# Attention with clustered keys and two feed-forward layers on one core: ranks and scaled probabilities change places on GpSimd

## The chip, the cores and the metric

The kernel runs on one core of one Trainium2 chip. The metric is the time on the device in microseconds (us) of the whole kernel, as the median of several executions. The engines are TensorE (PE in the rows, its weight loads PEld), VectorE (DVE), ScalarE (ACT), GpSimd (POOL) and SyncE (SP), which here only starts DMAs.

## What is computed

Sixteen heads (2 batches of 8), each with 768 rows of 64 numbers for q, k and v, and 16 centroids a head. Every q and k row belongs to the centroid with which it has the largest product; attention is allowed only between rows of the same cluster. Two feed-forward layers on 1536 tokens follow.

```python
q_assign = np.argmax(np.einsum('bhsd,hcd->bhsc', q_n, c_n), axis=-1)
k_assign = np.argmax(np.einsum('bhsd,hcd->bhsc', k_n, c_n), axis=-1)
mask = q_assign[:, :, :, None] == k_assign[:, :, None, :]
scores = np.where(mask, scale * np.matmul(q, k.transpose(0, 1, 3, 2)), -1000000000.0)
attn = np.exp(scores - np.max(scores, axis=-1, keepdims=True))
attn = attn / (np.sum(attn, axis=-1, keepdims=True) + 1e-09)
x = np.matmul(attn, v)  # then x @ w_in, a rational function, @ w_out
# then x @ w_in2, h - tanh(h), @ w_out2
```

## The kernel before, in words

Each engine has a program of its own, written out by hand; within it the instructions run in the written order, and semaphores tie the programs together. Numbers are kept as a high and a low part, so that most products take several matmuls.

The attention stage works on tiles of 128 query rows, six a head and 96 in all, numbered k. In every program the loop over k issues what belongs to step k, and r = k modulo 6 says where in its head a tile stands. For a tile the work goes round the engines:

- TensorE makes the scores of tile k + 4 (`score_tile`, L966), VectorE takes their row maximum (`row_max`, L775), ScalarE their exponentials with the row sum (`exp_tile`, L550, tile k + 3), VectorE the inverse of the sum for two tiles at a time at even k (`row_inverse`, L781 and L782, tiles k + 2 and k + 3), and GpSimd scales the two tiles with it (`scale_probs`, L407).
- TensorE turns the scaled tile k round (`transpose_probs`, L979, six matmuls), ScalarE copies it as the high part (L557), VectorE makes the low part (`pt_low`, L788, two halves), and TensorE multiplies with v (`values`, L996).

Beside this runs the preparation of a coming head g. GpSimd splits its q, k and v into two parts (L416, L424 and L433, each with an L407 ahead of it), and TensorE turns them round (L945). TensorE makes the similarities with the centroids at r = 5 (`unit` SIM, L929), and VectorE reads them (`read_sim`, L737) and takes the maximum of each row at r = 0 (`read_top`, L743). Then the one-hot pattern is made: GpSimd turns the similarities into ranks so that a tie has one winner (`rank_hot`, L439, L441 and L442, step r = 2), VectorE takes the largest rank (`read_top2`, L748) and compares with it (`finish_hot`, L755, L757 and L758). TensorE turns the pattern round at r = 5 (`unit` HOT, L935), ScalarE copies it, and SyncE spreads it with six DMAs into the operand of the scores of head g.

What sets the order at that place: TensorE's program has for each step the transposes of tile k, then a unit that is due (HOT at r = 5), then the scores of tile k + 4, then the values of earlier tiles, then SIM. Heads 0 and 1 get their pattern in another way; `rank_hot` runs for heads 2 to 15. VectorE's comparison waits for the ranks (`hot_ranked`), and TensorE's HOT unit for both halves of the comparison (`hot_done`):

```python
                elif u == HOT:
                    pe.wait_ge(hot_done, 2 * (g + 1))
```

After the attention stage (about 290 us) come the two feed-forward layers, in which TensorE works almost without a pause.

Of the kernel before, what the change touches and what calls it, by code (L numbers as in the profile page):

```python
# [5 lines left out]
def clustered_attention_then_two_ffns(  # L6
# [31 lines left out]
    HEADS = B * H  # L38
    PAIRS = HEADS // 2
    HALVES = 2 * HEADS  # L40
    T = S // P
# [36 lines left out]
    with ctx:  # L78
# [150 lines left out]
        def prepared(g, u):  # L229

            return unit_order.index((g, u)) + 1
# [165 lines left out]
        def _(pool):  # L397
            chain = [0]

            def link(ins):  # L400

                chain[0] += 1
                ins.then_inc(pool_chain, 1)
                pool.wait_ge(pool_chain, chain[0])

            def hi_of(dst, src, factor=1.0):
                return pool.tensor_scalar(dst, src, factor, 1.0, ALU.mult, ALU.mult)  # L407

            def split_q(g):

                pool.wait_ge(q_in[g % 2], 16 * (g // 2 + 1))
                if g > 0:
                    pool.wait_ge(prep_done, prepared(g - 1, Q1))
                src = raw_q[g % 2][:, :].rearrange("p (t d) -> p t d", t=T)
                link(hi_of(nq[:, :, 0:D].bitcast(F32R), src))
                pool.tensor_tensor(nq[:, :, D:2 * D], src, nq[:, :, 0:D], ALU.subtract).then_inc(q_split, 1)  # L416

            def split_k(g):

                pool.wait_ge(k_in[g % 2], 16 * (g // 2 + 1))  # L420
                pool.wait_ge(prep_done, prepared(g - 1, K1))
                src = raw_k[g % 2][:, :].rearrange("p (t d) -> p t d", t=T)
                link(hi_of(nk[:, :, D:2 * D].bitcast(F32R), src))
                pool.tensor_tensor(nk[:, :, 0:D], src, nk[:, :, D:2 * D], ALU.subtract).then_inc(k_split, 1)  # L424

            def split_v(g):

                pool.wait_ge(v_in, 16 * (g + 1))
                if g >= 2:
                    pool.wait_ge(pv_done, 2 * (g - 2) + 2)  # L430
                src = raw_v[:, :].rearrange("p (t d) -> p t d", t=T)
                link(hi_of(v2[g % 2][:, :, 0:D], src))
                pool.tensor_tensor(v2[g % 2][:, :, D:2 * D], src, v2[g % 2][:, :, 0:D].bitcast(F32),  # L433
                                   ALU.subtract).then_inc(v_split, 1)

            def rank_hot(g):

                pool.wait_ge(top_done, g - FIRST + 1)
                link(pool.tensor_tensor(hot[:, :, :], sim[:, :, :],  # L439
                                        top[:, :].unsqueeze(2).broadcast_to([P, 2 * T, C]), ALU.subtract))  # L440
                link(pool.tensor_scalar(hot[:, :, :], hot[:, :, :], HUGE, -2.0 * C, ALU.mult, ALU.max))  # L441
                pool.tensor_tensor(hot[:, :, :], hot[:, :, :], rank[:, :].unsqueeze(1).broadcast_to([P, 2 * T, C]),  # L442
                                   ALU.add).then_inc(hot_ranked, 1)

            def scale_probs(m):
                pool.wait_ge(rinv_done, m + 1)
                hi_of(probs[m % PROBS][:, :], probs[m % PROBS][:, :], rinv[:, m % 12:m % 12 + 1]).then_inc(probs_scaled, 1)

            def x_low(pair, half):
                cols = x_cols(pair, half)  # L450
                pool.wait_ge(x_hi_done, 2 * pair + half + 1)
                pool.tensor_tensor(x_lo[:, cols], xf[half][:, :], x_hi[:, cols].bitcast(F32),  # L452
                                   ALU.subtract).then_inc(x_lo_done, 1)

            def split_weights(c):
                pool.wait_ge(w_hi_done, c + 1)
                pool.tensor_tensor(w_lo[c % NF][:, :], w_raw[c % NF][:, :], w_hi[c % NF][:, :].bitcast(F32),
                                   ALU.subtract).then_inc(w_lo_done, 1)
# [16 lines left out]
            for k in range(TILES):  # L475
                r = k % T
                if r == 0 and 3 <= (k + 18) // T < HEADS:
                    split_q((k + 18) // T)
                if r == 1 and 3 <= (k + 17) // T < HEADS:
                    split_k((k + 17) // T)  # L480
                if r == 2 and 2 <= (k + 10) // T < HEADS:
                    rank_hot((k + 10) // T)
                if r == 3 and 1 <= (k + 3) // T < HEADS:
                    split_v((k + 3) // T)
                if r == 5:
                    s = (k - 11) // T
                    if s >= 1 and s % 2 == 1:
                        x_low(s // 2, 0)
                        x_low(s // 2, 1)
                if k in POOL_CHUNK_AT:  # L490
                    split_weights(POOL_CHUNK_AT[k])
                if k % 2 == 0 and k + 2 < TILES:
                    scale_probs(k + 2)
                    scale_probs(k + 3)

            def g_low(n):
                pool.wait_ge(g_hi_done, n + 1)
                pool.tensor_tensor(g_lo[n % 2][:, :], f_t[n % 2][:, :], g_hi[n % 2][:, :].bitcast(F32),  # L498
                                   ALU.subtract).then_inc(g_lo_done, 1)
# [191 lines left out]
        def _(dve):  # L691
            chain = [0]

            def link(ins):

                chain[0] += 1
                ins.then_inc(dve_chain, 1)
                dve.wait_ge(dve_chain, chain[0])
# [46 lines left out]
            def read_top2(g):  # L745

                dve.wait_ge(hot_ranked, g - FIRST + 1)
                link(dve.reduce_max(top2[:, :], hot[:, :, :], AX.X))  # L748

            def finish_hot(g):  # L750

                if g > 0:
                    dve.wait_ge(prep_done, prepared(g - 1, HOT))
                q_nat, k_nat = (hot_nat[:, i, :].rearrange("p (t c) -> p t c", t=T) for i in range(2))
                link(dve.tensor_tensor(k_nat, hot[:, T:2 * T, :],  # L755
                                       top2[:, T:2 * T].unsqueeze(2).broadcast_to([P, T, C]), ALU.not_equal))
                dve.tensor_scalar(hot_nat[:, 1, :], hot_nat[:, 1, :], -BIG, None, ALU.mult).then_inc(hot_done, 1)  # L757
                dve.tensor_tensor(q_nat, hot[:, 0:T, :], top2[:, 0:T].unsqueeze(2).broadcast_to([P, T, C]),  # L758
                                  ALU.is_equal).then_inc(hot_done, 1)
# [31 lines left out]
            def add_halves(hh):  # L791

                s, half = divmod(hh, 2)
                rows = slice(D * (s % 2), D * (s % 2) + D)
                dve.wait_ge(part_done, hh + 1)
                if s % 2 == 0 and s >= 2:
                    dve.wait_ge(x_lo_done, 2 * (s // 2 - 1) + half + 1)
                dve.tensor_tensor(xf[half][rows, :], pv_ps[rows, 0:HALF], pv_part[rows, :],
                                  ALU.add).then_inc(xf_done, 1)
# [63 lines left out]
            for k in range(TILES):  # L863
                r = k % T
                if k % HT == 0 and k >= T:
                    add_halves(k // HT - 2)
                pt_low(k, 0)
                if r == 0 and 2 <= (k + 12) // T < HEADS:
                    read_top((k + 12) // T)
                pt_low(k, 1)  # L870
                if r == 3 and 2 <= (k + 9) // T < HEADS:
                    read_top2((k + 9) // T)
                if k + LOOK < TILES:
                    row_max(k + LOOK)
                if r == 3 and 2 <= (k + 9) // T < HEADS:
                    finish_hot((k + 9) // T)
                if k % 2 == 0 and k + 2 < TILES:
                    row_inverse(k + 2, 2)
                if r == 5 and 2 <= (k + 13) // T < HEADS:
                    read_sim((k + 13) // T)  # L880
                if k == 8:
                    dve.wait_ge(coef_in, 32)
                    dve.tensor_scalar(coef[:, 0:4], coef_raw[:, 0:4], -1.0, None, ALU.mult).then_inc(cent_dve, 1)
                    dve.tensor_copy(coef[:, 4:5], coef_raw[:, 4:5]).then_inc(cent_dve, 1)
                    dve.memset(coef[:, 6:7], 1.0 + 1e-6).then_inc(cent_dve, 1)
                if k == TILES - 2:
                    dve.wait_ge(cent_act, 4)
                    dve.wait_ge(cent_dve, 3)
                    tile1(0)
# [224 lines left out]
```

## Time and profile before

| | |
|---|---|
| median of 3 runs | 821.11 us (820.96 to 825.21) |
| profiled execution, its own time | 823.63 us |
| its span | 821.8 us |
| busy: TensorE, weight loads | 96%, 83% |
| busy: VectorE, ScalarE, GpSimd | 64%, 61%, 43% |
| chain that ended last | TensorE 55%, GpSimd 20%, VectorE 13% |
| 64.42 to 243 us: TensorE, VectorE, GpSimd busy | 173.82, 160.62, 139.60 of 178.58 us |

The span is the time between the first and the last instruction in the trace of one execution, and the execution's own time has a little around it. In the rows, a start and a duration are in us from the start of the span; what stands in brackets at a row's end is how long the engine was idle before it and what ended that. A row with x2 or x6 merges instructions that follow each other; its duration is from the start of the first to the end of the last.

### The profile page before, as it was taken

The page shows a single profiled execution, that of the slowest core. Times are in us where ns is not written, and L with a number is a line of the kernel's source. Part 1 is how long each engine was busy: PE and PEld are TensorE (multiplying, and loading weights), DVE is VectorE, ACT ScalarE, POOL GpSimd, SP SyncE. Part 2 cuts the span into 40 slices and gives each one's busy share as a digit, 9 for nine tenths or more (in the row PEclk, how much of TensorE's full clock was granted, in tenths as well). Part 3 has the DMA queues.
Part 4 walks back from the last instruction along what each step waited for, and adds up shares of the span by engine and source line. Part 5 has one row for each costly group of instructions (what it writes and reads, how often), then busy time and mean ns, then how long its engine had stood idle before and what let it go on. Part 6 is the DMA issues. An engine that isn't in the chain of part 4 may idle for free.

```text
span 821.8 us, 11654 instructions
## 1 busy us (share of the span) xinstructions
PE 791.9 (96%) x4066; PEld 680.3 (83%) x4066; DVE 526.7 (64%) x910; ACT 501.5 (61%) x954; POOL 353.0 (43%) x377
## 2 busy tenths in 40 slices
PE   5899999999999899999999999999999999999998
PEld 5789998989898787888788888888888888888886
DVE  4599889898988879999977787995311211111111
ACT  3578788888888877878776777777422222222222
POOL 5467787877877723213222222226622222222222
PEclk7699999999999999999999999999999999999999
DMA  4723323332330205200000011115100100001001
GB/s 129 188 72 76 85 73 83 85 77 72 83 74 19 68 11 154 77 0 1 1 0 1 1 51 52 52 52 170 35 1 1 51 1 1 0 9 44 1 0 52
DMA packets 39082, 41.17 MB, mean 50 GB/s; under 512 B 4720, under 2 KB 30320, under 8 KB 39024
## 3 DMA queue, kind: packets, MB, share of 16 engines
q1 hardware_dynamic: 39024, 40.42, 17.5%
q8 instruction: 33, 0.54, 0.3%
q14 instruction: 25, 0.20, 0.1%
HBM read 26.25 MB, written 3.15 MB: 36 GB/s over the span
## 4 chain that ended last, share of the span: by engine, by line
PE 55%; POOL 20%; DVE 13%; issue 6%; ACT 3%; SPq 2%; DMA 1%; POOLq 0%; DVEq 0%; ACTq 0%
PE y_ps L1060 27%; PE h_ps L1039 25%; POOL probs L407 9%; DVE f_bc L841 2%; DVE f_t L860 2%; DVE w_lo L815 2%; DVE f_bc L858 2%; POOL nq L416 2%; DVE f_a L854 2%; POOL v L433 1%; POOL nk L424 1%; POOL hot L441 1%; POOL x_lo L452 1%; DVE f_t L846 1%; POOL hot L442 1%
## 5 line engine op out<-in xcount | busy, mean ns | idle before, releaser
L498 POOL TENSOR_TENSOR g_lo<-f_t,g_hi 128x512 fp32r<-128x512 f32 x96 | 125.1, 1303 | 377.7 <-ACT g_hi L594 377.7
L897 DVE TENSOR_TENSOR f_t<-h_ps,f_a 128x512 f32<-128x512 f32 x48 | 33.2, 691 | 203.4 <-ACT f_a L673 203.4
L1039 PE MATMUL h_ps<-x_hi,w_hi 128*128 128x512 f32 x384 | 149.5, 389 | 1.3 <-DVE w_lo L815 1.3
L1039 PE MATMUL h_ps<-x_lo,w_hi 128*128 128x512 f32 x384 | 149.5, 389 | 0.0
L1039 PE MATMUL h_ps<-x_hi,w_lo 128*128 128x512 f32 x384 | 149.4, 389 | 0.0
L594 ACT ACTIVATE g_hi<-f_t 128x512 fp32r<-128x512 f32 x96 | 60.8, 633 | 138.8 <-PE y_ps L1060 123.4
L407 POOL TENSOR_SCALAR probs<-probs,rinv 128x768 f32<-128x768 f32 x96 | 86.3, 911 | 69.2 <-DVE rinv L782 65.9
L557 ACT ACTIVATE pt_hi<-pt_ps 128x384 fp32r<-128x384 f32 x192 | 85.3, 492 | 48.3 <-PE pt_ps L979 47.1
L788 DVE TENSOR_TENSOR pt_lo<-pt_ps,pt_hi 128x384 fp32r<-128x384 f32 x192 | 98.5, 547 | 13.8 <-ACT pt_hi L557 13.1
L775 DVE TENSOR_REDUCE nmax<-s_ps 128x1 f32<-128x768 f32 x96 | 91.0, 948 | 7.4 <-PE s_ps L966 6.5
L979 PE MATMUL pt_ps<-ident,probs 128*128 128x128 f32 x576 | 85.1, 283 | 6.7 <-POOL probs L407 5.6
L550 ACT ACTIVATE probs<-s_ps,nmax 128x768 f32<-128x768 f32 x96 | 87.1, 907 | 2.4 <-DVE nmax L775 2.4
L1039 PEld LDWEIGHTS h_ps<-x_hi,w_hi 128*128 128x128 f32 x384 | 72.0, 188 | 16.6 <-DVE w_lo L815 1.8
L1039 PEld LDWEIGHTS h_ps<-x_lo,w_hi 128*128 128x128 f32 x384 | 72.1, 188 | 15.0
L1039 PEld LDWEIGHTS h_ps<-x_hi,w_lo 128*128 128x128 f32 x384 | 72.1, 188 | 14.9
L979 PEld LDWEIGHTS pt_ps<-ident,probs 128*128 128x128 f32 x576 | 67.4, 144 | 19.1 <-POOL probs L407 13.3
L673 ACT ACTIVATE f_a<-h_ps 128x512 f32<-128x512 f32 x48 | 28.7, 598 | 83.8 <-PE h_ps L1039 83.2
L1060 PE MATMUL y_ps<-g_hi,w_hi 128*128 128x512 f32 x192 | 75.2, 392 | 1.1 <-DVE x_lo L821 1.0
L1060 PE MATMUL y_ps<-g_lo,w_hi 128*128 128x512 f32 x192 | 74.8, 390 | 0.0
L1060 PE MATMUL y_ps<-g_hi,w_lo 128*128 128x512 f32 x192 | 74.8, 389 | 0.0
L1060 PE MATMUL y_ps<-w_hi,g_hi 128*128 128x512 f32 x192 | 74.7, 389 | 0.0
L1060 PE MATMUL y_ps<-w_lo,g_hi 128*128 128x512 f32 x192 | 74.7, 389 | 0.0
(122 smaller groups left out, 1571.7 us busy)
## 6 DMA issues: line engine op xcount, KB each, us to landing
w_raw<-in_moe_w_in_dram SPq DMA_DIRECT2D x32, 256.0 KB, 2.9
w_raw<-in_moe_w_out_dram SPq DMA_DIRECT2D x32, 256.0 KB, 3.7
ka<-qk_b SPq DMA_DIRECT2D x32, 192.0 KB, 3.0
raw_q<-in_q_dram SPq DMA_DIRECT2D x16, 192.0 KB, 2.6
raw_k<-in_k_dram SPq DMA_DIRECT2D x16, 192.0 KB, 2.9
raw_v<-in_v_dram SPq DMA_DIRECT2D x16, 192.0 KB, 3.1
qk_b<-qa SPq DMA_DIRECT2D x16, 192.0 KB, 2.7
out_dram<-f_bc SPq DMA_DIRECT2D x12, 256.0 KB, 2.1
```

The lines of the kernel that those rows point to most:

```text
L407: return pool.tensor_scalar(dst, src, factor, 1.0, ALU.mult, ALU.mult)
L498: pool.tensor_tensor(g_lo[n % 2][:, :], f_t[n % 2][:, :], g_hi[n % 2][:, :].bitcast(F32), ALU.subtract).then_inc(g_lo_done, 1)
L550: act.activation(probs[m % PROBS][:, :].rearrange("p (a c) -> p a c", a=2), s_ps[m % 2][:, :, 0:HALF], ACT.Exp, bias=nmax[:, m % 12:m % 12 ...
L557: act.activation(pt_hi[k // HT % 2][:, HT * h:HT * h + HT, tq * P:(tq + 1) * P], pt_ps[h][:, 0:HALF].rearrange("p (c q) -> p c q", c=HT), ...
L594: act.activation(g_hi[n % 2][:, :], f_t[n % 2][:, :], ACT.Copy).then_inc(g_hi_done, 1)
L673: act.activation(f_a[n % 2][:, :], h_ps[n % 4][:, :], ACT.Tanh).then_inc(tanh_done, 1)
L775: dve.tensor_reduce(nmax[:, m % 12:m % 12 + 1], s_ps[m % 2][:, :, 0:HALF], AX.XY, ALU.max, negate=True).then_inc(max_done, 1)
L788: dve.tensor_tensor(pt_lo[k // HT % 2][at], pt_ps[h][:, 0:HALF].rearrange("p (c q) -> p c q", c=HT), pt_hi[k // HT % 2][at].bitcast(F32), ...
L897: dve.tensor_tensor(f_t[n % 2][:, :], h_ps[n % 4][:, :], f_a[n % 2][:, :], ALU.subtract).then_inc(g_done, 1)
L979: last = pe.transpose(pt_ps[h][:, i * P:(i + 1) * P], probs[k % PROBS][:, c * P:(c + 1) * P], ident[:, :])
L1039: last = pe.matmul(h_ps[n % 4][:, :], w[f][:, ws], x[:, cols], start=(kt == 0 and i == 0), stop=(kt == KT - 1 and i == 2))
L1060: last = pe.matmul(y_ps[m][:, :], weights, moving, start=(f == 0 and i == 0), stop=(f == NF - 1 and i == 2))
```

## The change

GpSimd issues `rank_hot` after the two `scale_probs` of step r = 2 instead of ahead of them. VectorE issues `read_top2` and `finish_hot` in step r = 4 instead of r = 3, for the same head. Nothing else changes, and the programs of TensorE, ScalarE and SyncE are the same instruction for instruction.

```diff
@@ GpSimd's loop over k @@
-                if r == 2 and 2 <= (k + 10) // T < HEADS:
-                    rank_hot((k + 10) // T)
                 if r == 3 and 1 <= (k + 3) // T < HEADS:
                     split_v((k + 3) // T)
...
                 if k % 2 == 0 and k + 2 < TILES:
                     scale_probs(k + 2)
                     scale_probs(k + 3)
+                if r == 2 and 2 <= (k + 10) // T < HEADS:
+                    rank_hot((k + 10) // T)
@@ VectorE's loop over k @@
                 pt_low(k, 1)
-                if r == 3 and 2 <= (k + 9) // T < HEADS:
-                    read_top2((k + 9) // T)
+                if r == 4 and 2 <= (k + 8) // T < HEADS:
+                    read_top2((k + 8) // T)
                 if k + LOOK < TILES:
                     row_max(k + LOOK)
-                if r == 3 and 2 <= (k + 9) // T < HEADS:
-                    finish_hot((k + 9) // T)
+                if r == 4 and 2 <= (k + 8) // T < HEADS:
+                    finish_hot((k + 8) // T)
```

GpSimd, around step r = 2 of one head, before:

```order
L424 TENSOR_TENSOR nk<-raw_k,nk 128x6x64
L439 TENSOR_TENSOR hot<-sim,top 128x192
L441 TENSOR_SCALAR hot<-hot 128x192
L442 TENSOR_TENSOR hot<-hot,rank 128x192
L407 TENSOR_SCALAR probs<-probs,rinv 128x768 x2
L407 TENSOR_SCALAR v_0<-raw_v 128x6x64
L433 TENSOR_TENSOR v_0<-raw_v,v_0 128x6x64
```

The same place on GpSimd after the change:

```order
L424 TENSOR_TENSOR nk<-raw_k,nk 128x6x64
L407 TENSOR_SCALAR probs<-probs,rinv 128x768 x2
L439 TENSOR_TENSOR hot<-sim,top 128x192
L441 TENSOR_SCALAR hot<-hot 128x192
L442 TENSOR_TENSOR hot<-hot,rank 128x192
L407 TENSOR_SCALAR v_0<-raw_v 128x6x64
L433 TENSOR_TENSOR v_0<-raw_v,v_0 128x6x64
```

The three instructions of the ranks have gone behind the two scalings, and stand directly ahead of the split of v. (`hot` holds the ranks, `probs` a tile of probabilities, `rinv` the inverse of its row sums, `v_0` the split v.)

VectorE, from step r = 3 to the inverse in step r = 4, before:

```order
L788 TENSOR_TENSOR pt_lo<-pt_ps,pt_hi 128x3x128 x2
L748 TENSOR_REDUCE top<-hot 128x12
L775 TENSOR_REDUCE nmax<-s_ps 128x1
L755 TENSOR_TENSOR hot_nat<-hot,top 128x96
L757 TENSOR_SCALAR hot_nat<-hot_nat 128x96
L758 TENSOR_TENSOR hot_nat<-hot,top 128x96
L788 TENSOR_TENSOR pt_lo<-pt_ps,pt_hi 128x3x128 x2
L775 TENSOR_REDUCE nmax<-s_ps 128x1
L781 TENSOR_SCALAR rsum_e<-rsum 128x2
L782 RECIPROCAL rinv<-rsum_e 128x2
```

The same place on VectorE after the change:

```order
L788 TENSOR_TENSOR pt_lo<-pt_ps,pt_hi 128x3x128 x2
L775 TENSOR_REDUCE nmax<-s_ps 128x1
L788 TENSOR_TENSOR pt_lo<-pt_ps,pt_hi 128x3x128 x2
L748 TENSOR_REDUCE top<-hot 128x12
L775 TENSOR_REDUCE nmax<-s_ps 128x1
L755 TENSOR_TENSOR hot_nat<-hot,top 128x96
L757 TENSOR_SCALAR hot_nat<-hot_nat 128x96
L758 TENSOR_TENSOR hot_nat<-hot,top 128x96
L781 TENSOR_SCALAR rsum_e<-rsum 128x2
L782 RECIPROCAL rinv<-rsum_e 128x2
```

L748, L755, L757 and L758 have gone behind the L788 pair of tile r = 4. They stand now around the row maximum of that step and ahead of its inverse.

## Rows read from the trace of the kernel before

**Rows 1.** The page, busy time of each engine with its share of the span.

```profile
PE 791.9 (96%) x4066; PEld 680.3 (83%) x4066; DVE 526.7 (64%) x910; ACT 501.5 (61%) x954; POOL 353.0 (43%) x377
```

**Rows 2.** Waits, 64.4 to 260 us: who waited for whom, total us, times, longest.

```profile
PEld pt_ps L979 <- POOL probs L407: 10.6, 19, 1.1
...
DVE sim L737 <- PE pr_ps L929: 8.5, 12, 0.7
...
PEld pr_ps L945 <- issue: 1.9, 5, 0.4
```

**Rows 3.** Timeline of the weight loads, 206 to 211 us: start, duration, engine.

```profile
206.37 0.19 PEld L996 LDWEIGHTS pv_ps<-pt_lo,v 128*128 128x128 f32 x1
207.32 0.64 PEld L979 LDWEIGHTS pt_ps<-ident,probs 128*128 128x128 f32 x6 [0.77 <-POOL probs L407]
207.93 0.36 PEld L945 LDWEIGHTS pr_ps<-ident,nk 128*128 128x128 f32 x3
...
209.59 0.75 PEld L979 LDWEIGHTS pt_ps<-ident,probs 128*128 128x128 f32 x6
210.32 0.24 PEld L935 LDWEIGHTS pr_ps<-ident,hot_nat 128*96 128x96 f32 x2
```

**Rows 4.** Timeline of GpSimd, 204 to 213 us.

```profile
204.24 0.51 POOL L439 TENSOR_TENSOR hot<-sim,top 128x192 f32<-128x192 f32 x1
...
206.36 1.79 POOL L407 TENSOR_SCALAR probs<-probs,rinv 128x768 f32<-128x768 f32 x2
...
211.10 1.79 POOL L407 TENSOR_SCALAR probs<-probs,rinv 128x768 f32<-128x768 f32 x2 [1.35 <-DVE rinv L782]
```

**Rows 5.** Timeline of VectorE, 205 to 211 us.

```profile
205.04 0.17 DVE L782 RECIPROCAL rinv<-rsum_e 128x2 f32<-128x2 f32 x1
...
206.77 0.34 DVE L748 TENSOR_REDUCE top<-hot 128x12 f32<-128x192 f32 x1
...
208.02 0.25 DVE L755 TENSOR_TENSOR hot_nat<-hot,top 128x96 f32<-128x96 f32 x1
208.30 0.41 DVE L757 TENSOR_SCALAR hot_nat<-hot_nat 128x96 f32<-128x96 f32 x1
208.62 0.24 DVE L758 TENSOR_TENSOR hot_nat<-hot,top 128x96 f32<-128x96 f32 x1
...
210.84 0.17 DVE L782 RECIPROCAL rinv<-rsum_e 128x2 f32<-128x2 f32 x1
```

**Rows 6.** Timeline of the next head, 221 to 227 us.

```profile
221.49 0.17 DVE L782 RECIPROCAL rinv<-rsum_e 128x2 f32<-128x2 f32 x1
...
223.49 0.64 PEld L979 LDWEIGHTS pt_ps<-ident,probs 128*128 128x128 f32 x6 [0.56 <-POOL probs L407]
...
226.49 0.24 PEld L935 LDWEIGHTS pr_ps<-ident,hot_nat 128*96 128x96 f32 x2
```

**Rows 7.** Timeline of ScalarE, the copy of tile r = 4.

```profile
207.91 0.87 ACT L557 ACTIVATE pt_hi<-pt_ps 128x384 fp32r<-128x384 f32 x2 [0.66 <-PE pt_ps L979]
```

**Rows 8.** Timeline of the first head with ranks, 44.5 to 46 us.

```profile
44.66 1.01 POOL L433 TENSOR_TENSOR v<-raw_v,v 128x384 fp32r<-128x384 f32 x1
44.80 0.99 DVE L755 TENSOR_TENSOR hot_nat<-hot,top 128x96 f32<-128x96 f32 x1
...
45.82 0.21 DVE L757 TENSOR_SCALAR hot_nat<-hot_nat 128x96 f32<-128x96 f32 x1
```

**Rows 9.** Timeline of the last head with ranks, 253.5 to 262 us.

```profile
253.93 0.17 DVE L782 RECIPROCAL rinv<-rsum_e 128x2 f32<-128x2 f32 x1
...
255.10 0.19 PEld L996 LDWEIGHTS pv_ps<-pt_hi,v 128*128 128x128 f32 x1 [1.18 <-issue]
...
256.84 0.64 PEld L979 LDWEIGHTS pt_ps<-ident,probs 128*128 128x128 f32 x6 [1.09 <-POOL probs L407]
...
261.08 0.24 PEld L935 LDWEIGHTS pr_ps<-ident,hot_nat 128*96 128x96 f32 x2
```

**Rows 10.** Stretch 258 to 259 us: length, busy time of PE, PEld, DVE, ACT, POOL, then PEclk.

```profile
258.00:259.00 1.00, 1.00 (x5) 1.00 (x4) 1.00 (x4) 1.00 (x2) 0.92 (x2) 0.50 0.00 0
```

## The prediction

> **What bounds the kernel now.** I read the page first, then the list of waits for the steady stretch of the attention stage, then the timelines of GpSimd, VectorE and the weight loads of TensorE for one head. TensorE is busy for 96% of the span [rows 1], VectorE for 64% and GpSimd for 43%. So the change can only matter where TensorE waits for the other two, and all of it lies in the attention stage, since neither moved step is issued later.
>
> The unit of the argument is one head: six tiles, called steps r = 0 to 5 by k modulo 6. In the steady stretch the weight loads of TensorE wait 10.6 us in 19 places for scaled probabilities [rows 2]. The largest share is one wait a head, at r = 4: the timeline has a load at 206.56 (206.37 and 0.19) and the next at 207.32, after a wait of 0.77 us for GpSimd [rows 3]. GpSimd's timeline shows why: the ranks start at 204.24, the scaling of tiles r = 4 and 5 at 206.36, directly behind them [rows 4]. The factor had been there since 205.21 (205.04 and 0.17, [rows 5]). That wait is what the change can take away. The second thing to see is that the step that turns the hot pattern round on TensorE (L935, at 210.32, [rows 3]) waits for nothing today: VectorE had finished its input at 208.86 (208.62 and 0.24, [rows 5]), 1.46 us earlier. That slack is what the change spends.
>
> **The change part by part.** Nothing is added or removed: in each of 14 heads three GpSimd instructions go behind two others, and four VectorE instructions go one step later. No DMA moves in any program.
>
> *Step 1, the scaling goes first.* A scaling starts 0.09 us after its factor (reciprocal ends 211.01 by the same 0.17, scaling starts 211.10, [rows 4]; its reciprocal stood at 210.84, [rows 5]). So it starts at 205.30 in place of 206.36. One scaling takes 0.91, TensorE follows 0.05 later (206.36 + 0.91 + 0.05 = 207.32, [rows 3, 4]), so tile r = 4 is ready at 206.26, before TensorE wants it at 206.56. The 0.77 us wait goes. After a wait the six loads take 0.61 us (207.32 to 207.93), without one 0.73 (209.59 to 210.32, [rows 3]), so the real gain is 0.65 us. In every second head the wait is 0.56 [rows 6] and the gain 0.44.
>
> *Step 2, the ranks go later.* They start when two scalings are through, 205.30 + 1.79 = 207.09, and take 2.10 (204.24 to 206.36, [rows 4]). They are ready at 209.19 and VectorE can read them at 209.27. Queued behind them on GpSimd is the split of v, which then ends near 210.8; the scaling after it could not start before 211.1 even today [rows 4], so this costs nothing. If that cover of about 1 us were gone, each 0.1 us would delay tile r = 0 of the next head by as much.
>
> *Step 3, VectorE compares at r = 4.* VectorE reaches the comparison earlier than the ranks: ScalarE's copy of tile 4 stood at 207.91 [rows 7] and comes 0.6 us earlier, a first L788 can run behind its first half of 0.5, and two L788 take 1.0, so that with the old comparison out of the way at r = 3 they end near 208.8. It waits some 0.4 us for the ranks, with the row maximum, the inverse and the next L788 queued behind it. From there I take the old spacings: L748 to L755 1.25 with the row maximum between them, L755 to L758 0.60, and 0.24 for L758 [rows 5]. 209.27 + 2.09 = 211.36, and 0.07 to reach TensorE: 211.43.
>
> *Step 4, TensorE waits at the turning step.* The PE order is unchanged. It reaches L935 at 210.32 − 0.65 = 209.67 and can start at 211.43. It stands for 1.76 us with the scores of tile k + 4, the values of r = 5 and the similarities queued behind. Against today that is +1.11 us a head. In the other kind of head the reciprocal ends at 221.66; 221.75 + 1.79 + 2.10 + 0.08 + 2.09 + 0.07 = 227.88 against 226.49 [rows 6]: +1.39 us.
>
> *Does the delay stay?* Yes, as far as I can see. VectorE waits for TensorE in every head before it reads the similarities (8.5 us in 12 heads, [rows 2]), and what feeds the next head comes after that point. GpSimd and VectorE are only 0.7 to 0.9 us later there, TensorE 1.1 to 1.4, so nothing else stops it, and nothing before that point lets it catch up. One thing is given back: TensorE's five waits of up to 0.4 us before the q units [rows 2], where GpSimd was late, should go partly; I take 0.2 us each, 1.0 us.
>
> *The port between the two engines.* L755 took 0.99 us in the first such head, where GpSimd's L433 ran from 44.66 to 45.67, and 0.25 at 208.02; L757 took 0.21 there and 0.41 at 208.30 [rows 5, 8]. In the new place L755 starts at 210.51 against an L433 that ends near 210.8, so it ends at about 210.92 in place of 210.76; but L757 then has the port to itself and gives 0.19 back. I cost the pair at nothing; if L757 stays at 0.41, it is 0.16 a head, 2 us in all. The Trainium skill, SBUF — State Buffer, section Who interferes with whom, states that a VectorE instruction with two SBUF inputs contends with a GpSimd instruction that reads SBUF, and that the later one fully blocks. Both rows agree with it; by that rule alone, without the relief of L757, the sum would be 2 us higher.
>
> *First and last head.* In the first, the scaling waits for its factor anyway, so nothing is gained there; the same spacings give about +1.0 us. In the last head, TensorE is slow today and reaches L935 only at 261.08; from the reciprocal at 253.93 the new chain gives 254.19 + 6.13 = 260.32 [rows 9]: −0.75 us.
>
> *Sum.* 7 heads × 1.11 + 5 × 1.39 + 1.0 − 0.75 = 15.0, less 1.0 for the q units: +14 us. The profiled execution took 823.63 us with a span of 821.8, so it would take 837.6. It lies 2.5 us above the median of the runs, 821.11; against that the forecast is **835 us**.
>
> *Bounds of the unknown wait.* No row shows L935 waiting in the steady state. From below: if the ranks cost VectorE no wait at all, its own work from 208.8 still ends at 210.9, +0.65 us a head, about +8 us. From above: 1.4 us plus 0.16 for the port in 13 heads, +20 us. I take the value between, because its parts are spacings of the same head. The likeliest case alone spans 829 to 841 us.
>
> **The rivals.** *Faster.* The scaling gain stays and the turning step is not late. This needs the comparison finished by 209.6, that is 1.7 us less than the chain of steps 2 and 3. Then 0.65 × 7 + 0.44 × 5 and some 2 us in the last head are gained: 9 us, 812 us. For it speaks that the wait of 0.77 us is real; against it that 2.09 us of the row maximum and the comparison lie on VectorE between its L788 and the end, whenever the ranks come. Chance 0.05. The tipping point to slower is a turning step that comes more than 0.65 us behind TensorE.
>
> *No difference.* The wait only changes place: 0.65 us lost at L935 for 0.65 gained at the scaling; it needs a chain 1.1 us shorter. That the edit moves nothing is excluded by the instruction order. Together 0.04, at 821 us.
>
> *TensorE's clock falls.* It is granted 0.50, which is 1.2 GHz, at 258 to 259 [rows 10], after two waits of 1.18 and 1.09 us that lie close together [rows 9], 2.27 us in all. The new wait, 1.76 us in one kind of head and 1.39 + 0.44 = 1.83 in the other, is not far below. From the first load of r = 4 to L935 that stretch took 4.24 us (256.84 to 261.08) against 3.00 (207.32 to 210.32): 1.24 us each time. In 13 heads it is 16 us more, 851 us. The Trainium skill, TensorE: Matmul & The Clock Gate, section A second HAM failure mode: psum-queue depth-cycling, says that short idle pauses between groups of matmuls, frequent enough, make the clock go back and forth; by that rule this rival is the outcome. That the waits of today, up to 0.77 us a head, leave the clock alone speaks against it. Chance 0.16 for the fall in many heads.
>
> *The forecast*: 0.75.
>
> **How the numbers follow.** The likeliest case gives 835 and its own 829 to 841. With 0.91 of the chance at 829 or above, the range begins at 829; above, it takes in the clock rival to 851. A measurement of this kernel tells 0.5%, 4.1 us, from no change. Faster by more: 0.05; within it: 0.04; slower: 0.91.
>
> **What would show it.** In the changed profile: the wait of L979 for GpSimd at r = 4 gone (step 1); L439 right behind two scalings (step 2); L748 with a wait of about 0.4 us and L758 ending 2.1 us after L748 starts (step 3); TensorE waiting 1.6 to 1.9 us at L935 for L758 in 12 heads, and each head 1.0 to 1.4 us longer than today (step 4); a granted clock of 1.00 throughout the steady stretch. I am wrong if L935 waits less than 0.7 us, if the next heads catch up, or if 0.50 stands in the clock after L935.

## The result

The changed kernel takes 836.27 us (median of 4 runs, 835.64 to 838.45) against 822.37 us (820.96 to 825.21) for the kernel before in runs on the same chip: ratio 1.0169 [1.0133, 1.0206]. The forecast was 835 us in a range of 829 to 851, slower. Its profiled execution took 835.96 us with a span of 834.2, 12.4 us more than the span before.

The page of the changed kernel: the busy time of the engines has hardly moved against [rows 1].

```profile
PE 792.5 (95%) x4066; PEld 681.5 (82%) x4066; DVE 528.2 (63%) x910; ACT 502.8 (60%) x954; POOL 353.1 (42%) x377
```

So the 12.4 us are waiting. The list of waits of the changed kernel, 64.4 to 275 us (columns as in [rows 2]), names it:

```profile
PEld pr_ps L935 <- issue: 22.1, 13, 1.8
PE pr_ps L935 <- DVE hot_nat L758: 19.4, 13, 1.6
...
DVE sim L737 <- PE pr_ps L929: 11.9, 12, 1.0
...
DVE top L748 <- POOL hot L442: 5.0, 12, 0.5
PEld pt_ps L979 <- POOL probs L407: 3.3, 12, 0.6
```

TensorE now waits 13 times, 1.7 us each, for VectorE's comparison. Its wait for the scaled probabilities has gone from 10.6 us in 19 places [rows 2] to 3.3 in 12. Below is one head of the changed kernel, the same kind as the one of [rows 3 to 5]. The weight loads of TensorE:

```profile
216.72 0.75 PEld L979 LDWEIGHTS pt_ps<-ident,probs 128*128 128x128 f32 x6
...
219.13 0.75 PEld L979 LDWEIGHTS pt_ps<-ident,probs 128*128 128x128 f32 x6
221.59 0.17 PEld L935 LDWEIGHTS pr_ps<-ident,hot_nat 128*96 128x96 f32 x2 [1.72 <-issue]
```

GpSimd, whose ranks stand behind the two scalings:

```profile
215.47 1.81 POOL L407 TENSOR_SCALAR probs<-probs,rinv 128x768 f32<-128x768 f32 x2 [1.02 <-DVE rinv L782]
217.23 0.53 POOL L439 TENSOR_TENSOR hot<-sim,top 128x192 f32<-128x192 f32 x1
...
218.79 0.60 POOL L442 TENSOR_TENSOR hot<-hot,rank 128x192 f32<-128x192 f32 x1
...
219.96 1.00 POOL L433 TENSOR_TENSOR v<-raw_v,v 128x384 fp32r<-128x384 f32 x1
```

VectorE, from the factor of r = 4 to the comparison:

```profile
215.20 0.17 DVE L782 RECIPROCAL rinv<-rsum_e 128x2 f32<-128x2 f32 x1
...
219.42 0.35 DVE L748 TENSOR_REDUCE top<-hot 128x12 f32<-128x192 f32 x1 [0.45 <-POOL hot L442]
219.85 0.96 DVE L775 TENSOR_REDUCE nmax<-s_ps 128x1 f32<-128x768 f32 x1
220.73 0.34 DVE L755 TENSOR_TENSOR hot_nat<-hot,top 128x96 f32<-128x96 f32 x1
221.10 0.21 DVE L757 TENSOR_SCALAR hot_nat<-hot_nat 128x96 f32<-128x96 f32 x1
221.23 0.25 DVE L758 TENSOR_TENSOR hot_nat<-hot,top 128x96 f32<-128x96 f32 x1
```

From the factor to L935 it is now 6.39 us (215.20 to 221.59), before it was 5.28 (205.04 to 210.32, [rows 3, 5]): +1.11. From one L935 to the next the trace of before has 16.17 to 16.20 and 16.37 to 16.41 us in turn, the changed one 17.19 to 17.21 and 17.39 to 17.42: about +1.02 in each of 12 periods, 12.2 us. The first L935 of the row comes 1.1 us later (48.56 for 47.46), and the last gap is 0.84 shorter (17.36 for 18.20). That adds up to 12.5 us, the whole difference of the spans; from the last L935 to the end both take about 560.7 us.

### The profile page after: what moved, and what is told of

Its sections match the earlier page's. It is cut to its first block, busy times and chain, and to the rows that moved or that the text cites. A ratio compares the mean times of both kernels' runs of the same rounds, so it can differ in the third digit from the quotient of the medians.

```text
span 834.2 us, 11654 instructions
## 1 busy us (share of the span) xinstructions
PE 792.5 (95%) x4066; PEld 681.5 (82%) x4066; DVE 528.2 (63%) x910; ACT 502.8 (60%) x954; POOL 353.1 (42%) x377
## 4 chain that ended last, share of the span: by engine, by line
PE 66%; DVE 19%; POOL 7%; ACT 4%; issue 2%; DMA 1%; SPq 1%; DVEq 0%; POOLq 0%
PE y_ps L1060 26%; PE h_ps L1039 25%; PE s_ps L966 4%; DVE nmax L775 4%; PE pv_ps L996 4%; POOL probs L407 3%; PE pt_ps L979 3%; PE pr_ps L929 2%; DVE pt_lo L788 2%; DVE f_bc L841 2%; DVE f_t L860 2%; DVE w_lo L815 2%; DVE f_bc L858 2%; DVE f_a L854 1%; POOL hot L441 1%
## 5 line engine op out<-in xcount | busy, mean ns | idle before, releaser
L407 POOL TENSOR_SCALAR probs<-probs,rinv 128x768 f32<-128x768 f32 x96 | 86.4, 912 | 79.7 <-DVE rinv L782 79.7
L788 DVE TENSOR_TENSOR pt_lo<-pt_ps,pt_hi 128x384 fp32r<-128x384 f32 x192 | 98.8, 550 | 13.9 <-ACT pt_hi L557 12.6
L979 PE MATMUL pt_ps<-ident,probs 128*128 128x128 f32 x576 | 83.5, 280 | 1.2 <-DVE pt_lo L788 0.7
L979 PEld LDWEIGHTS pt_ps<-ident,probs 128*128 128x128 f32 x576 | 67.1, 142 | 10.9 <-POOL probs L407 5.5
```

The lines of the kernel that those rows point to most:

```text
L788: dve.tensor_tensor(pt_lo[k // HT % 2][at], pt_ps[h][:, 0:HALF].rearrange("p (c q) -> p c q", c=HT), pt_hi[k // HT % 2][at].bitcast(F32), ...
L979: last = pe.transpose(pt_ps[h][:, i * P:(i + 1) * P], probs[k % PROBS][:, c * P:(c + 1) * P], ident[:, :])
```

## The experiments

Each is compared with runs of the kernel before on the same chip; ratios are to those. Where a kernel has lines more or less, its line numbers are shifted by one to three: L934 and L936 below are the turning step L935, L976 is L979, L752 and L754 are the first instruction of the comparison (L755), L756 the second (L757).

**1. GpSimd's half alone** (e1_gpsimd_only): the ranks behind the scalings, VectorE's two functions left at r = 3. Against the changed kernel, cut (`finish_hot` goes back likewise):

```
-                if r == 4 and 2 <= (k + 8) // T < HEADS:
-                    read_top2((k + 8) // T)
+                if r == 3 and 2 <= (k + 9) // T < HEADS:
+                    read_top2((k + 9) // T)
...
```

> The theory: the cost of the change is the chain scaling, ranks, comparison that ends at L935 on TensorE; the row maximum between comparison and ranks is part of it. Here GpSimd alone has the new order and VectorE compares at r = 3 as before. The ranks are still ready only at about 209.3 on the clock of the head shown, VectorE wants them at 206.8, so L748 waits about 2.4 us, with the next L788 pair behind it. TensorE's transposes of r = 5 then wait for that pair and L935 comes about 2.5 us later a head than before: about 852 us (846 to 858). The rival that only VectorE's later place costs and GpSimd's new order is a pure gain expects about 813 us. The rival that GpSimd's later split of v and later scaling cost the time expects about 836 us, as with the whole change.

Measured: 880.14 us, ratio 1.0698 [1.0660, 1.0736]. Timelines of VectorE and the weight loads, and the granted clock (the column before the DMA share) of stretches:

```profile
190.10 0.35 DVE L748 TENSOR_REDUCE top<-hot 128x12 f32<-128x192 f32 x1 [2.56 <-POOL hot L442]
```

```profile
192.74 0.71 PEld L979 LDWEIGHTS pt_ps<-ident,probs 128*128 128x128 f32 x6 [2.91 <-issue]
```

```profile
188.00:192.00 4.00, 2.15 (x15) 1.81 (x13) 1.83 (x5) 1.51 (x4) 3.37 (x5) 1.00 0.09 32
...
196.00:200.00 4.00, 4.00 (x21) 4.00 (x20) 1.25 (x3) 0.85 (x2) 1.66 (x3) 0.50 0.26 76
```

The wait of VectorE is there (2.56 us) and TensorE stands 2.91 us behind it. The rest was not expected: after this wait the granted clock is 0.50, 1.2 GHz, for most of the stretch from 194 to 204. The clock rival, which the changed kernel does not show, is what happens here. The time lies above the expected 846 to 858, and the clock is what the expectation lacked. The run also tells why VectorE's half belongs to the change: with the ranks late and VectorE early, all queued behind VectorE's wait is late.

**2. VectorE's half alone** (e2_vector_only): GpSimd in its old order, VectorE at r = 4. Against the changed kernel, the ranks go back ahead of the scalings (cut):

```
+                if r == 2 and 2 <= (k + 10) // T < HEADS:
+                    rank_hot((k + 10) // T)
...
-                if r == 2 and 2 <= (k + 10) // T < HEADS:
-                    rank_hot((k + 10) // T)
```

> VectorE compares at r = 4, GpSimd keeps the old order, so the ranks are ready long before and L748 waits for nothing. The theory: the wait of 0.77 us before L979 at r = 4 stays, L788 of r = 4 ends at 209.4 as before, the chain from there is L748, row maximum, comparison, 2.1 us, and L935 comes 1.2 us later than before, less about 0.2 that comes back: 834 us (831 to 838), nearly the same as the whole change although the ranks are early. The rival that the lateness of the ranks is what costs expects 821 to 823 us.

Measured: 834.74 us, 1.0151 [1.0130, 1.0171], as expected. The weight loads that wait at r = 4 and at L935:

```profile
216.12 0.64 PEld L979 LDWEIGHTS pt_ps<-ident,probs 128*128 128x128 f32 x6 [0.74 <-POOL probs L407]
220.19 0.17 PEld L935 LDWEIGHTS pr_ps<-ident,hot_nat 128*96 128x96 f32 x2 [1.05 <-issue]
```

The ranks are early, L748 waits for nothing, and the time is almost that of the changed kernel (heads of 17.18 and 17.37 us). So the later place of the comparison costs nearly all of it; the later ranks add nearly nothing, because what the earlier scaling gives (0.74 us at L979) comes back as a longer wait at L935 (1.72 for 1.05).

**3. The comparison ahead of the row maximum** (e3_compare_first), on the changed kernel: `finish_hot` moves ahead of `row_max` at r = 4.

> The whole change, but VectorE makes the comparison directly after L748 and the row maximum of that step after it. The theory: L758 ends 0.88 us earlier, the wait at L935 falls from 1.7 to about 0.8 us a head, and a head takes 0.1 to 0.3 us more than before: 824 us (821 to 827). The rival that the time is lost behind L935 (later spreading DMAs, GpSimd's later scaling, a later exponential) expects 833 us or more, since those do not get earlier by it or, the exponential, get later.

Measured: 836.27 us, 1.0174 [1.0146, 1.0202], a miss. GpSimd's split of v and VectorE's comparison:

```profile
221.25 1.00 POOL L433 TENSOR_TENSOR v<-raw_v,v 128x384 fp32r<-128x384 f32 x1
```

```profile
221.14 0.26 DVE L755 TENSOR_TENSOR hot_nat<-hot,top 128x96 f32<-128x96 f32 x1
221.44 0.88 DVE L757 TENSOR_SCALAR hot_nat<-hot_nat 128x96 f32<-128x96 f32 x1
222.24 0.24 DVE L758 TENSOR_TENSOR hot_nat<-hot,top 128x96 f32<-128x96 f32 x1
```

L757 ends with L433 and takes 0.88 us in place of 0.21, so L935 still waits 1.43. And the factor behind the comparison is later, and with it the scaling, GpSimd's low part of the attention output (x_lo) and VectorE's sum of the values (xf): VectorE's L798 now waits 2.3 us in 6 places for x_lo. So one kind of head is 0.3 us shorter than in the changed kernel (17.10 us) and the other 0.4 longer (17.58).

**4. L935 behind the scores of its step** (e4_hot_after_scores), on the changed kernel: in TensorE's loop `unit(g, HOT)` comes after `score_tile`.

> The whole change, but TensorE makes the scores of tile k + 4 ahead of L935 in step r = 5. The theory: 0.65 us of work now lies inside the wait, L935 waits about 1.05 us instead of 1.7, and the time is 0.65 us a head less than with the change: 828 us (826 to 831). The rival that VectorE is the engine that sets the head's length, and TensorE's wait only shows it, expects no change from the changed kernel, 836 us.

Measured: 835.36 us, 1.0150 [1.0123, 1.0177], a miss. L935 waits 1.1 us in place of 1.7, and eight of twelve heads are shorter than in the changed kernel, by 0.66 us in one kind (16.74 for 17.40) and 0.15 in the other (17.05 for 17.20). Three of the others last 17.86 to 17.90 us, and one, the first, 19.48; there the clock falls. Stretches of one of them:

```profile
205.00:206.00 1.00, 1.00 (x10) 0.91 (x9) 1.00 (x3) 1.00 (x3) 1.00 (x2) 1.00 0.91 250
...
207.00:208.00 1.00, 1.00 (x6) 1.00 (x6) 0.95 (x2) 0.18 (x1) 0.94 (x1) 0.50 0.12 24
```

**5. Both repairs** (e5_both_repairs): 3 and 4 together.

> The whole change with both repairs: the comparison ahead of the row maximum on VectorE and the scores ahead of L935 on TensorE. As the earlier runs showed, the first brings only 0.3 us a head at L935 (L757 stands behind GpSimd's split of v) and is given back by x_lo and the q units, the second brings 0.4 us a head where the clock stays. The theory: L935 waits about 0.8 us, and the time is 827 to 831 us, 829. If the waits simply added up as first thought (0.88 and 0.65 us a head), it would be 817. If VectorE alone set the head's length, 836.

Measured: 835.53 us, 1.0164 [1.0143, 1.0185], a miss. L935 waits 0.8 us, half of the changed kernel's, and the heads last 16.78 and 17.61 us: 0.6 less in one kind, 0.4 more in the other. Waits, 64.4 to 275 us:

```profile
PEld pv_ps L995 <- issue: 11.7, 13, 1.2
PEld pr_ps L934 <- issue: 10.6, 13, 0.9
PE pv_ps L995 <- DVE xf L798: 7.9, 13, 0.9
...
DVE xf L798 <- POOL x_lo L452: 4.3, 6, 0.7
```

The later factor holds the scaling, then x_lo, then xf, then TensorE's values. The recorded rival that VectorE alone sets the length of a head gives 836 us and fits the time. Against it speaks that VectorE is busy for only 153.1 of 172.0 us over ten of these heads (82.28 to 254.25); it is not excluded.

**6. Is the gain at the scaling real?** (e6_short_ranks): the kernel before, its ranks shortened. It leaves the subtraction of the top and the scaling L441 out of heads 2 to 15, so its ranks are not the reference's.

```
-                link(pool.tensor_tensor(hot, sim, top, ALU.subtract))
-                link(pool.tensor_scalar(hot, hot, HUGE, -2.0 * C, ALU.mult, ALU.max))
-                pool.tensor_tensor(hot, hot, rank, ALU.add).then_inc(hot_ranked, 1)
+                pool.tensor_tensor(hot, sim, rank, ALU.add).then_inc(hot_ranked, 1)
```

> The kernel before, with the first two of GpSimd's three rank instructions left out in heads 2 to 15 (the subtraction of the largest similarity and the scaling with its floor; the third adds the rank to the similarity itself). The orders are the old ones. It shows what the removed wait is worth with nothing paid for it: the scaling for r = 4 comes as early as with the change, the comparison stays at r = 3. The theory: 0.65 and 0.44 us a head less in turn, and 1 to 2 us in the last head: 814 us (812 to 816). If the wait before L979 only moves to VectorE or to the q units, 820 to 822 us.

Measured: 825.81 us, 1.0042 [1.0027, 1.0057]: not faster, a little slower. The wait at r = 4 is gone, and the comparison now meets the split of v, which comes earlier:

```profile
210.04 1.01 POOL L433 TENSOR_TENSOR v<-raw_v,v 128x384 fp32r<-128x384 f32 x1
```

```profile
210.40 0.77 DVE L752 TENSOR_TENSOR hot_nat<-hot,top 128x96 f32<-128x96 f32 x1
```

```profile
212.16 0.71 PEld L976 LDWEIGHTS pt_ps<-ident,probs 128*128 128x128 f32 x6 [0.82 <-issue]
```

The wait of 0.77 us has become one of 0.82 a step later. In the other kind of head the same VectorE instruction takes 0.96 us; the heads last 16.51 and 16.73 us.

**7. The factor first** (e7_inverse_first): experiment 5 with `row_inverse` ahead of the comparison at r = 4.

> Both repairs, and VectorE makes the inverse of step r = 4 ahead of L748, inside its wait for the ranks. The next scaling, x_lo and the split of q then come about 1 us earlier than in the run with both repairs, and TensorE's waits for xf and for the q units (0.54 and 0.44 us in every second head) go. The theory that these are what gave the repair back expects 825 us (823 to 828). If they do not matter, the same as with both repairs.

Measured: 837.28 us, 1.0186 [1.0163, 1.0209], a miss. VectorE's comparison, and GpSimd beside it:

```profile
220.29 0.76 DVE L755 TENSOR_TENSOR hot_nat<-hot,top 128x96 f32<-128x96 f32 x1
221.09 0.80 DVE L757 TENSOR_SCALAR hot_nat<-hot_nat 128x96 f32<-128x96 f32 x1
```

```profile
219.92 1.02 POOL L433 TENSOR_TENSOR v<-raw_v,v 128x384 fp32r<-128x384 f32 x1
220.93 1.90 POOL L407 TENSOR_SCALAR probs<-probs,rinv 128x768 f32<-128x768 f32 x2
```

The waits for x_lo are gone, as wanted. But L755 now ends with L433 (in 12 of 14 heads it takes 1.10 us or more, the one shown is among the shortest), and L757 with the first of the two scalings that the earlier factor set off; L935 waits 1.7 us again.

**8. The same with GpSimd's old order** (e8_old_gpsimd): experiment 7 with the ranks ahead of the scalings.

> As the last, but GpSimd with its old order, so that the ranks are ready early, and the split of v is over at 209.7 when VectorE compares; L755 and L757 have the port to themselves. L758 then ends at about 210.9 against 210.97, when TensorE has made the scores. The theory (the change costs what the comparison lies behind TensorE's wish, and neither the step r = 4 as such nor the number of the step) expects no wait at L935 and 821 to 824 us: the loss of the change gone although VectorE still compares at r = 4. The rival that any comparison at r = 4 is too late expects 828 us or more.

Measured: 863.26 us, 1.0507 [1.0462, 1.0552], the worst miss among the repairs. L755 (0.82) and L757 (0.80) lie beside the two scalings, which start at 221.95, and in most heads L758 takes 0.6 or 1.1 us as well, for 0.25 alone. L935 waits 1.3 to 2.6 us (3.9 in the last head), and in many heads the clock is at 0.50 afterwards (heads of 17.8 to 21.3 us, mean clock 0.958).

**9. Short ranks, free port** (e9_short_ranks_free_port): experiment 6, and GpSimd waits with the split of v until the comparison is done.

```
             if g >= 2:
                 pool.wait_ge(pv_done, 2 * (g - 2) + 2)
+            if 1 <= g < HEADS - 1:
+                pool.wait_ge(hot_done, 2 * (g + 2))
```

> The kernel before with the short ranks of e6_short_ranks (the subtraction of the top and the scaling to a power are left out of GpSimd's ranks in heads 2 to 15, so the output is not the reference's), and GpSimd's split of v at r = 3 now waits until VectorE has finished the comparison. Theory (the two engines' shared port ate the gain of e6_short_ranks): the comparison's first step falls from 0.77 to about 0.25 us, GpSimd has 3.8 us idle there so the split costs nothing, the wait of about 0.8 us before TensorE's transposes of r = 5 falls to 0.2 to 0.3, and the heads last 15.9 to 16.2 us instead of 16.5 and 16.7: about 818 us. Rival (VectorE's own work at r = 3 and 4 is the bound, the port does nothing): 825 us as e6_short_ranks.

Measured: 817.38 us, 0.9944 [0.9925, 0.9963], as expected. Heads of 16.01 us, and:

```profile
204.77 0.25 DVE L754 TENSOR_TENSOR hot_nat<-hot,top 128x96 f32<-128x96 f32 x1
205.06 0.21 DVE L756 TENSOR_SCALAR hot_nat<-hot_nat 128x96 f32<-128x96 f32 x1
```

```profile
205.62 0.51 POOL L407 TENSOR_SCALAR v<-raw_v 128x384 fp32r<-128x384 f32 x1 [1.76 <-DVE hot_nat L757]
```

One added wait of GpSimd makes the kernel 8 us faster than experiment 6. The heads are 0.50 and 0.72 us shorter than there, which is what the first instruction of the comparison gets back (0.25 for 0.77 and 0.96), so this shows the port's share. Against the kernel before they are 0.37 and 0.16 us shorter: a part of the gain at the scaling is there where the comparison does not pay for it. Little is left beyond, since TensorE is busy for 158.9 of 160.2 us over ten heads (78.54 to 238.73).

**10. L935 one step later too** (e10_unit_one_later), on the changed kernel: the unit's step goes from -7 to -6 for heads 2 to 15, so TensorE, ScalarE's copy and SyncE's spreading follow VectorE.

> The changed kernel, and TensorE's transposes of the one-hot values (L935) one step later too, from r = 5 to r = 0, where no unit stands (ScalarE's copy and SyncE's spreading go with it). Theory of the prediction (the whole cost is L935 waiting for a comparison that comes one step later, and the shorter wait for the scaled probabilities is real): no wait of 1.7 us at L935, at most 0.2 to 0.4 us for the bank that VectorE's read of the similarities frees, heads of 15.8 to 16.1 us, about 817 us, faster than before. Rival 1 (VectorE has 3.5 us of work in a step of 2.45 us where the comparison stands, and its later splits hold TensorE's next transposes for about 0.8 us, as in e6_short_ranks): 822 to 826 us. Rival 2 (the six transfers behind L935 now end too late for the scores, 1.8 us each behind one another): over 830 us with waits before the scores of r = 2.

Measured: 842.04 us, 1.0233 [1.0213, 1.0253]: the second rival. Weight loads:

```profile
210.91 0.17 PEld L935 LDWEIGHTS pr_ps<-ident,hot_nat 128*96 128x96 f32 x2 [0.60 <-DVE sim L737]
...
217.13 0.30 PEld L966 LDWEIGHTS s_ps<-ka,qa 128*128 128x128 f32 x2 [1.13 <-issue]
```

L935 now stands behind the similarities on the same bank and waits 0.60 us for VectorE to read them. The six transfers of its result are issued from 211.84, 3.86 us long, and the scores wait for the last: 1.13 us in one kind of head, 0.3 to 0.5 in the other, 2.93 once.

**11. Comparison first, port free** (e11_compare_first_free_port): experiment 3, the split of v moved to r = 0 of the next head.

> e3_compare_first (the changed kernel, the comparison ahead of VectorE's row maximum at r = 4), and GpSimd's split of v moved from r = 3 to r = 0 of the next head, behind the split of q, where nothing of it lies beside the comparison. Theory (port): the comparison's second step falls from 0.88 to 0.21 us, L935 waits 0.8 instead of 1.42 us, the waits for x_lo get no longer, the heads last about 16.5 and 17.0 us, 828 us. Rival (the port's share is small or taken up by the later inverse and the later values): 834 to 837 us as e3_compare_first.

Measured: 900.89 us, 1.0954 [1.0934, 1.0974]. The port theory's part came true: L755 0.26 and L757 0.21 us, and L935 waits only 0.18. But SyncE's queue was overlooked. Its load of the next v waits for that split, and the spreading of the one-hot values is queued behind it:

```profile
222.45 1.15 SPq L316 DMA_DIRECT2D ka<-qk_b  x2
230.98 0.33 SPq L292 DMA_DIRECT2D raw_v<-in_v_dram  x1
231.42 3.86 SPq L325 DMA_DIRECT2D qk_b<-hot_t  x6
```

In the changed kernel L325 follows its own L935 by 0.94 us (221.59, 222.53), here by 8.55 (222.87, 231.42), and the scores wait 3.1 to 3.9 us a head. The clock falls behind these waits as well (0.50 at 216 to 218 us), and the mean over 113.77 to 246.57 us is 0.88. It says nothing on what the port alone is worth in the changed kernel; that stays open.

**12. A shorter rank that computes the same** (e12_tiny_ranks_free_port), on the kernel before:

```
-                link(pool.tensor_scalar(hot[:, :, :], hot[:, :, :], HUGE, -2.0 * C, ALU.mult, ALU.max))
...
-                pool.memset(rank[:, c:c + 1], float(C - c)).then_inc(rank_ready, 1)
+                pool.memset(rank[:, c:c + 1], float(C - c) / BIG).then_inc(rank_ready, 1)
```

and the wait of experiment 9 in `split_v`.

> The kernel before, computing all that the reference computes, with GpSimd's ranks one instruction shorter: the scaling L441 (0.85 us) goes, and the ranks that are added are made tiny instead (C - c over 2 to the 100th), so that an entry below the top stays below it by far more than a rank; and GpSimd's split of v at r = 3 waits until VectorE has finished the comparison, as in e9_short_ranks_free_port. Theory (what before loses is GpSimd's ranks ahead of the scalings, 0.65 us a head at TensorE's transposes of r = 4, of which the port lets through a part): the wait there falls from 0.75 to 0 to 0.2 us, the comparison's steps take 0.25, 0.21 and 0.25 us, heads of 16.0 to 16.1 us, about 818 us. Rival (the ranks, 0.5 us longer than in e9_short_ranks_free_port, still end too late, or the comparison waits for them and the split of v behind it is late for the scaling of r = 4): 822 to 826 us.

Measured: 819.17 us, 0.9965 [0.9952, 0.9977], about as expected and the fastest version that computes everything, by 0.35%. Its waits, 64.4 to 275 us:

```profile
POOL v L407 <- DVE hot_nat L759: 19.1, 12, 1.7
...
PEld pt_ps L980 <- POOL probs L407: 3.7, 10, 0.8
```

TensorE's wait for the scalings is 3.7 us in place of 10.6 [rows 2], and heads last 15.99 and 16.21 us. The two edits were not run apart here; what the added wait alone does to the kernel before wasn't tried.

## Why the prediction was right

*Step 1, the scaling goes first.* Right. It starts 0.10 us after its factor ends (215.37, 215.47), and the load at r = 4 waits for nothing, nor does it in the other kind of head.

*Step 2, the ranks go later.* Right: L439 follows two scalings, and from the factor's start to the end of L442 it is 4.19 us (215.20 to 219.39) where the text has 4.15 (205.04 to 209.19). The split of v behind them ends at 220.96, 0.97 before the next scaling; the cover was there.

*Step 3, VectorE compares at r = 4.* Right: a wait of 0.45 for 0.4 us, and L758 ends 2.06 us after L748 starts, for 2.09. Experiments 1 and 2 show the two halves apart.

*Step 4, TensorE waits at the turning step.* Right: 1.72 us for 1.76; +1.11 us in the head shown, exactly as forecast, and 1.06 to 1.10 in the others of its kind. In the other kind the chain from the factor to L935 is 6.38 us (197.79 to 204.17) for 6.39 forecast.

*Does the delay stay?* Right, with two terms a little small. From VectorE's read of the similarities to the factor the head shown takes 7.91 us in both traces; the other takes 7.71 for 7.99 before. I had given back 0.2 us a head for the q units, and it is 0.28; the wait of 0.39 us is gone, and one of 0.25 for GpSimd stands in its place. And from L935 to that read the changed kernel needs 3.12 us for 3.18, since the weights go in faster after a wait (0.17 for 0.24): 0.06 us in every head, which the sum left out. So the second kind grew by 1.04 and not by 1.19. With 12.4 us in place of the forecast 14, the sum is off by 1.6, of which these two terms make 1.1 (0.06 in twelve heads, 0.08 in five). The medians, 822.37 and 836.27, lie 13.9 us apart; that this is so near to the forecast is in part luck, since the runs of one kernel spread over 3 to 4 us.

*First and last head.* Right in the chain: from the factor to L935 it takes 6.38 us in both (42.18 to 48.56, 267.17 to 273.55). The two ends are no clean comparison, though. The trace of before has the clock at 0.50 at 40 to 42 and at 258 to 260 us, and the changed one has 1.00 at both places.

*The port.* The cost of nothing was right here: L755 0.34 us in the head shown and 0.38 in the others (0.25 before), L757 0.21 (0.41). What the text missed is how much it governs the neighbourhood: in five of the experiments (3, 5, 6, 7 and 8) an instruction of the comparison beside GpSimd's work took mostly 0.5 to 0.9 us more. The Trainium skill, SBUF — State Buffer, section Who interferes with whom, states that the later instruction fully blocks; L757 in experiment 3 and L755 in 7 do end 0.07 and 0.11 us after L433. Of that section the text used only what it says of two SBUF inputs. It also counts `tensor_scalar`, which L757 is, among the instructions that can take the shared ports, and the traces agree (0.88 us in experiment 3). So the relief of L757 belongs to that rule as well, and the extra 2 us that the text drew from it do not follow.

*The rivals.* "Faster" and "no difference" failed where the text said, at the 2.06 us between the comparison's start and its end. Yet the text took the 0.65 us at the scaling as gained whenever the turning step is in time. Experiment 6 shows that this is not so: even with the ranks cut and the comparison left at r = 3, the gain was lost at the port. The 812 us of the rival had no such term; the nearest run to it is 817.38 (experiment 9). By the busy time of the profile the rival was also too large: it counts 6.75 us in twelve heads, and the table of before has TensorE idle for only 4.76 us in eleven (178.58 less 173.82).

*The clock.* 1.00 throughout the steady stretch of the changed kernel's trace. Here the rival at 0.16 did not come, but the clock fell in several heads of experiments 1, 4, 8 and 11, and in single places of 3, 5, 7, 10 and 12. Two of the four runs of the changed kernel have a mean clock of 0.990 and 0.984 (836.57 and 838.45 us) in place of 0.999; where it fell in them no trace shows.

## What to carry to other kernels

A wait that a consumer shows is only worth its length if nothing else is due directly behind it: shorten the supposed cause by itself (6) before giving up slack elsewhere, as the change did. When a step moves on one engine, list what waits for it in every queue, the transfers' too: the repairs failed at the bank and the transfers (10), at SyncE's queue (11), and at the shared port (3, 5, 7, 8). And where two engines share a port, making the one that has time wait for the other's short instructions can be the cheaper order (9 against 6).

## What was not expected of the hardware

VectorE's instructions on 128 × 96 elements, 0.21 and 0.25 us alone, took mostly 0.76 to 1.11 beside GpSimd's L433 or L407, with one SBUF input (L757) as with two (L755). Small size alone does not protect an instruction. L781, a `tensor_scalar` on 128 × 2 elements, takes 0.16 us alone; in the changed kernel it once took 0.81 and ended 0.02 us after GpSimd's split of the weights:

```profile
295.64 2.37 POOL L457 TENSOR_TENSOR w_lo<-w_raw,w_hi 128x1024 fp32r<-128x1024 f32 x1
297.22 0.81 DVE L781 TENSOR_SCALAR rsum_e<-rsum 128x2 f32<-128x2 f32 x1 [0.24 <-ACT probs L550]
```

L782, a reciprocal of the same size, also with one SBUF input, stayed at 0.17, beside GpSimd's work too (experiment 2 at 58.24 us, with L441 from 58.03 to 58.88); so did L883, a `tensor_scalar` on 128 × 4 elements, at 0.15 beside the same L441. Which forms are held was not settled.

The granted clock does not follow the length of a single wait. In the changed kernel 13 waits of 1.7 us left it at 1.00; in experiment 4, with waits of 1.1 us, it fell to 0.50 in some heads and not in others of the same order. What decides was not found.
